# Sharing one-hot rows between VectorE and GpSimd, and loading expert numbers at the start of a tile's steps

**Profile.** One profiled execution on the slowest core, in us unless ns is written; L12 is line 12 of the kernel. 1 busy time (PEld: TensorE's weight loads), 2 busy tenths in 40 slices (PEclk: granted clock), 3 DMA queues, 4 the chain that ended last, 5 costly groups with the idle time before them and its releaser, 6 DMA issues.

```text
span 825.9 us, 15262 instructions
## 1 busy us (share of the span) xinstructions
PE 816.7 (99%) x4713; PEld 726.4 (88%) x4714; DVE 504.0 (61%) x984; ACT 422.9 (51%) x782; POOL 431.2 (52%) x362
## 2 busy tenths in 40 slices
PE   8999999999999999999999999999999999999998
PEld 7999999999999887888888888888889999999897
DVE  7988788988989885322222223223377865675564
ACT  3788888788877763111112112112156755555554
POOL 6855667877875246378969967759322020000000
PEclk9999999999999999999999999999999999999999
DMA  5546343353544029987535635344344021000101
GB/s 146 145 98 214 83 103 86 94 154 95 147 121 132 8 86 307 354 270 227 199 136 198 203 139 192 118 174 149 130 150 131 14 64 39 0 1 1 39 1 38
DMA packets 65872, 103.01 MB, mean 125 GB/s; under 512 B 19679, under 2 KB 28895, under 8 KB 65326
## 3 DMA queue, kind: packets, MB, share of 16 engines
q1 hardware_dynamic: 54942, 78.40, 30.8%
q10 hardware_dynamic: 7536, 13.18, 4.8%
q0 software_dynamic: 3360, 11.01, 4.6%
HBM read 73.82 MB, written 17.09 MB: 110 GB/s over the span
## 4 chain that ended last, share of the span: by engine, by line
PE 93%; DVE 4%; issue 1%; ACT 1%; POOL 0%; DMA 0%; DVEq 0%; ACTq 0%
PE ps L1872 6%; PE ps L1901 6%; PE ps L1902 6%; PE ps L1877 6%; PE ps L1873 6%; PE ps L1905 5%; PE ps L1682 5%; PE ps L1699 5%; PE ps L1648 4%; PE ps L1683 4%; PE ps L1701 4%; PE ps L1700 4%; PE ps L2010 4%; PE ps L2012 4%; PE ps L2011 4%; PE ps L1972 4%
## 5 line engine op out<-in xcount | busy, mean ns | idle before, releaser
L702 POOL TENSOR_TENSOR W<-stage,W 128x2048 fp32r<-128x2048 f32 x32 | 147.4, 4607 | 2.2
L1172 DVE TENSOR_REDUCE mx<-ps 128x1 f32<-128x384 f32 x225 | 122.6, 552 | 16.3 <-PE ps L1648 16.2
L912 ACT ACTIVATE ph<-ps 128x576 fp32r<-128x576 f32 x144 | 93.9, 652 | 47.9 <-PE ps L1683 46.6
L1196 DVE TENSOR_TENSOR pl__84<-ps,ph 128x576 fp32r<-128x576 f32 x144 | 107.9, 749 | 16.3 <-ACT ps L917 16.0
L917 ACT ACTIVATE ps<-ps 128x576 f32<-128x576 f32 x144 | 93.5, 650 | 0.0
L1005 ACT CAST hh<-ps 128x512 fp32r<-128x512 f32 x50 | 26.9, 590 | 118.6 <-PE ps L1885 113.2
L1699 PE MATMUL ps<-ph,vs 128*65 128x288 f32 x288 | 86.1, 299 | 0.5 <-ACT ot L860 0.2
L1682 PE MATMUL ps<-qat,kt 128*128 128x288 f32 x288 | 83.8, 306 | 1.2 <-DVE qbt L1189 0.8
L1701 PE MATMUL ps<-ph,vs 128*65 128x288 f32 x288 | 84.9, 295 | 0.0
L1700 PE MATMUL ps<-pl__84,vs 128*65 128x288 f32 x288 | 84.7, 294 | 0.0
L1872 PE MATMUL ps<-W,xh 128*128 (+1 forms) x200 | 80.3, 401 | 0.6 <-issue 0.5
(11 more groups left out here) (247 smaller groups left out, 1937.8 us busy)
## 6 DMA issues: line engine op xcount, KB each, us to landing
stage<-in_moe_w_dram SPq DMA_DIRECT2D x32, 1024.0 KB, 5.3
y_slots<-ys ACTq DMA_DIRECT2D x25, 256.0 KB, 2.2
x_slots<-ring SPq DMA_DIRECT2D x22, 256.0 KB, 4.7
xs<-x_slots ACTq DMA_DIRECT2D x22, 256.0 KB, 3.2
kn<-in_k_dram SPq DMA_DIRECT2D x16, 288.0 KB, 3.6
vn<-in_v_dram SPq DMA_DIRECT2D x16, 288.0 KB, 2.8
qat<-qbt SPq DMA_DIRECT2D x30, 144.0 KB, 2.5
k<-kt SPq DMA_DIRECT2D x15, 288.0 KB, 3.3
```

The source lines that it names most:

```text
L702: pl.tensor_tensor(W[:, slot, 1, part], stage[:, j % 2, :], W[:, slot, 0, part].bitcast(F32), ALU.subtract).then_inc(w_ready, 1)
L1172: ve.tensor_reduce(mx3[:, i:i + 1], ps[:, bank_of(("m", i)), 0:PIECE], AX_X, ALU.max).then_inc(m_ev, 1)
```

**Old kernel.**

- times of 3 runs: 826.2, 828.6, 829.12 us; median 828.6 us
- profiled execution: 827.65 us, span 825.9 us
- TensorE busy: 816.7 us, 99% of the span
- VectorE, ScalarE, GpSimd busy: 504.0 us (61%), 422.9 us (51%), 431.2 us (52%)
- TensorE on the chain that ended last: 93%
- TensorE busy from 360 to 540 us: 180.0 of 180 us
- TensorE's wait for the weights that VectorE splits (L1441): 0.15 us, at 324.47 us
- granted clock of TensorE: 0.999

**Task.**

```python
# attention: batch 2, 8 heads, 1152 keys, head_dim 64, queries pooled by 2
q_pool = q.reshape(B, H, S // 2, 2, D).mean(axis=3)
attn = softmax(q_pool @ k.transpose(0, 1, 3, 2) / sqrt(D))
x = (attn @ v).transpose(0, 2, 1, 3).reshape(1152, 512)

# experts: E = 8, F = 1024
noisy = x @ w_gate + log1p(exp(x @ w_noise)) * noise
top2 = indices of the two largest of noisy;  top2_w = softmax over the two
for e in range(E):
    for k in range(2):
        mask = top2[:, k] == e
        h = np.maximum(x[mask] @ w1[e], 0.0)
        out[mask] += top2_w[mask, k, None] * (h @ w2[e])

# dense pair: d_ff = 2048
h = out @ w_in
result = (h * np.cos(h)) @ w_out
```

**Patch.** Of the second batch's five one-hot rows with n=0, VectorE now makes the first two, right behind that batch's places, and GpSimd the other three. The second run of idle matmuls has 2 instead of 4. In a tile's steps the expert numbers of tile t and of tile t+1 are loaded into TensorE's registers at the beginning, ahead of the transposes of the hidden values; before, each was loaded ahead of the products that use it. The number of loads in a step stays the same.

```diff
--- before.py
+++ after.py
@@ -782,7 +782,7 @@
             share_of(NHEAD - 2)
 
             pool.wait_ge(place_done, 2)
-            for i in range(QC, RT):
+            for i in range(QC + 2, RT):
                 last = pl.tensor_scalar(row_of[:, 0, i, :], iota_p[:, :], place_f[:, 0, 0, i:i + 1], tok[:, i:i + 1],
                                         ALU.is_equal, ALU.mult)
             last.then_inc(rows0_done, 1)
@@ -1401,6 +1401,7 @@
             dve.wait_ge(rank_done, 2)
             select_first(1, ranks_at(RANK1)[:, 0, :], sel1)
             places(1, ranks_at(RANK1))
+            rows_of(range(QC, QC + 2))
 
             dve.wait_ge(rank_done, 3)
             then(ve.tensor_scalar(tiles_i[:, 0, :], ps[:, COUNTS, 0:E], 1.0, float(P - 1), ALU.max, ALU.add))
@@ -1816,7 +1817,7 @@
             pe.wait_ge(o_norm, NHEAD)
             warm(WARM_R)
             first_tile(1, sel1)
-            warm(WARM_R)
+            warm(WARM_R // 2)
             pe.wait_ge(slot_of_done, 1)
             pe.wait_ge(rows_done, 2)
             pe.wait_ge(rows0_done, 1)
@@ -1855,8 +1856,7 @@
                 e = nc.values_load(et_i[0:1, bass.ds(t, 1)], engines=[pe.engine], min_val=0, max_val=E - 1)
                 return e, e % 2
 
-            def hidden(t):
-                e, slot = slot_of(t)
+            def hidden(t, e, slot):
                 pe.wait_ge(xh_ev, t + 1)
                 if isinstance(t, int) and t == 0:
                     pe.wait_ge(xl_ev, 1)
@@ -1876,7 +1876,6 @@
                     for c in range(DC):
                         last = pe.matmul(ps[:, n, :], xl[:, c, :], w_of(c, 0), start=False, stop=(c == DC - 1))
                     last.then_inc(h_done, 1)
-                return e, slot
 
             def turn_h(t):
                 for n in range(2):
@@ -1886,8 +1885,7 @@
                                             hid[:, n * BANK + c * P:n * BANK + (c + 1) * P], ident[:, :])
                     last.then_inc(th_done, 1)
 
-            def expert_out(t):
-                e, slot = slot_of(t)
+            def expert_out(t, e, slot):
                 pe.wait_ge(hh_ev, 2 * t + 2)
                 at_least(pe, y_ev, t)
 
@@ -1929,21 +1927,24 @@
                 last.then_inc(ft_done, 1)
 
             def tile_steps(t, left=3):
+                this = slot_of(t)
+                if left >= 1:
+                    after = slot_of(t + 1)
                 turn_h(t)
                 if left >= 1:
-                    hidden(t + 1)
+                    hidden(t + 1, *after)
                 if left >= 2:
                     turn_x(t + 2)
                 if left == 0:
                     late_rows(0)
                     add_tokens(0)
                     add_tokens(1)
-                expert_out(t)
+                expert_out(t, *this)
                 if left == 0:
                     add_tokens(2)
                     late_rows(1)
 
-            hidden(0)
+            hidden(0, 0, 0)
             turn_x(1)
             pe.wait_ge(table_done, 1)
             tile_steps(0)
```

**Forecast.** TensorE was taken as the bound, busy 99% of the span where the change acts. Gains of 0.9 and 0.48 us, less up to 0.4, made 1.0 to 1.4 us, for 827.4 us, range 825.2 to 829.4.

**After the run.** About level: a run takes 0.28% less time than it did.

The changed kernel takes 825.54 us (median of 13; 824.65 to 826.26), the one before 827.27 us (median of 13; 826.2 to 829.46). The ratio is 0.9972, 95% interval 0.9964 to 0.998, so the change saves 2.3 us (0.28% of 827.27), with the interval from 1.7 to 3.0 us. The two medians are only 1.73 us apart, because the times before fall in two groups (8 of the 13 up to 827.37 us, 5 from 828.6 us on) and their median lies in the lower one; the means, 827.73 and 825.35 us, are 2.4 us apart. The profiled executions have spans of 825.9 and 822.9 us.

The account below looks back on a forecast made before the run.

Parts of the forecast that it names:

- the sum: Whole change: 0.9 us (table) plus 0.48 us (first tile's stall), less up to 0.4 us, giving 1.0 to 1.4 us gained.
- The table starts at 301.0 us: Table of slots: with GpSimd's rows, idle matmuls and VectorE's tile numbers ending close together, products start 0.9 us earlier.
- The first tile's stall of 0.48 us goes: First tile, before the second tile's first product: loading ahead of the transposes that wait for VectorE removes TensorE's 0.48 us.
- Part of it may be lost again in the wait for the second expert's weights: At 324.5 us: waiting for the second expert's weights may take back up to 0.4 us of the 0.48 us.
- In the loop I expect nothing: Loop steps: loads run 2.9 us ahead of their products, so two loads of 0.3 us still fit; no gain.
- the rival: Loop: two loads ahead of the transposes use up the sequencer's lead, 22 tiles lose 0.3 us each, about 834 us; slower: 0.05.

**Why the prediction was wrong.**

The forecast was 827.4 us, a gain of 1.0 to 1.4 us, with 0.9 for a change within 0.5%. The measured gain is 2.3 us, 0.28%: the side was right and it is within 0.5%, but the size was about half of what came, and a difference clear of the measurement was forecast as one lost in the spread of the times. The step that failed is the sum. It had no term for TensorE's clock, which was worth about 0.7 us, and it took up to 0.4 us off for a wait where something was gained. It was also set off from 828.6 us, the median of three times of which two belong to a slower group; the kernel before takes 827.27 us (median of 13), so the forecast of 827.4 us stood level with it and 1.9 us above the 825.54 us measured.

The main cause of the measured gain is three things together: the table of slots starts about 0.9 us earlier, TensorE no longer stands for a register load in the first tile's step (0.55 us), and TensorE's clock no longer falls to half right behind the table, which in the kernel before cost about 1.6 us in some 4 of 10 executions. The last of these wasn't in the forecast at all.

1. **The table starts at 301.0 us: right.** Shared rows and two idle matmuls fewer were to bring it there. It started at 301.07 instead of 301.90, set by the two idle matmuls, with VectorE's tile numbers (300.70) and ScalarE's rows (300.88) close behind. With these two edits alone, and the loads left, the kernel took 826.48 us, and 827.4 us is what the kernel before takes at the full clock: 0.9 us. With the rows alone the table started at 301.45, so half of it needs the two idle matmuls gone.

2. **The first tile's stall of 0.48 us goes: right, and complete.** The stall stood ahead of the second tile's first product. The first step fell from 13.15 to 12.60 us (12.67 in a second profile). With only the next tile's load moved the step was 12.75 us, with only this tile's 13.14 us.

3. **"Part of it may be lost again in the wait for the second expert's weights": wrong.** The trace put 0.15 us at 324.47 down to the weights that VectorE splits. The register load ahead of it had run from 322.60 to 323.76, 1.15 us instead of the usual 0.30, behind which the product had to wait for its issue. The weights weren't what it waited for: with rows and idle matmuls changed alone, the same product began 0.17 us ahead of the end of that split. It was a second stall of the same kind. So the earlier loads gained here as well: the second step fell from 12.68 to 12.26 us in the profiled pair. In a second profile of the kernel before it was 12.28 us; it is a matter of how long that one load happens to take.

4. **"In the loop I expect nothing": the rival is out, the rest half settled.** The strongest way to the other side was that two loads in a row use up the sequencer's lead, for 834 us. With each load done twice, four in a row, the kernel took 825.4 us. But the steps also became 0.04 us shorter, 0.85 us in the profiled pair. At the full clock all six profiles with a load moved have 12.253 us and all six with late loads 12.293 us, also where the rows were the old ones; of five profiles with the lowered clock, loads early or late, three have 12.293 and two 12.253 us. TensorE doesn't wait there; the 512-column products behind the loads stand 0.23 us apart and a few ns closer after. Why, and whether each execution has it, isn't shown: with loads moved, the old rows and six idle matmuls the median was only 0.15 us under that of the kernel before at the full clock.

5. **The sum left the clock out, and that is the step that failed most.** The three times before, 826.2, 828.6 and 829.12 us, were read as spread. By all that the later series show they are two groups: in four series with the clock of each execution, 41 of 92 executions of the kernel before have a mean granted clock of 0.998 or less, and their medians lie 1.4 to 1.9 us above those of the rest. The profiled execution happened to be one with the full clock. With the loads alone moved, one profile shows the fall: right behind the table, for the expert products from about 305.1 to 308.5 us, which then stand 0.43 us apart instead of 0.23. What goes ahead of it is the wait for GpSimd's rows and the table's short products (26 columns). Changing only the number of idle matmuls moved the share from 10 of 11 executions with none (829.29 us) to 12 of 29 with four and none of 11 with six (827.32 us). Whether the short products have a part in it no run tests. The change ends the wait, and none of its 13 executions had the lower clock, nor any of 11 with the shared rows and two idle matmuls fewer alone. In the mean this is worth 41/92 of 1.6 us, 0.7 us.

Together: 0.9 us for the table, 0.7 us for the loads (with the loads alone, executions at the full clock took 826.66 against 827.40 us), and 0.7 us for the clock: 2.3 us. The second of these is the least sure: in another series, with six idle matmuls beside the moved loads, the difference at the full clock was only 0.15 us. That the three add up to the measured gain doesn't prove each. The 3.0 us between the two profiled spans are another sum: they hold nothing of the clock, but 0.42 us of one long register load, and 0.26 us in the dense pair that a second profile of the kernel before doesn't have either.

That the changed kernel still needs its two idle matmuls was seen by taking them out: 9 of 12 executions had the lower clock, and the median rose to 827.19 us.

The Trainium skill's page "TensorE: Matmul & The Clock Gate" (Why this matters for your kernels) warns of long pauses between bursts of matmuls, behind which the clock is back at its lower level. The traces here agree in kind but not in length: a wait of 0.2 us ahead of the table stood before the fall in some executions.

**What to carry to other kernels.**

Where times of one kernel fall in two groups, look at the mean granted clock of each execution before calling it spread; an edit that shortens a pause of TensorE can be worth more in the rarer, slower group than on the path that the one profile shows. Idle matmuls ahead of a wait should last until it ends and no longer: count them again whenever the wait moves. Load registers that select an operand ahead of any semaphore wait that doesn't need them, since behind such a wait the whole latency of the load can be bare (0.48 us here); and where a short wait stands beside a register load, check whether it is the load's, whatever it is put down to.

**What the runs showed of the hardware that wasn't expected.**

- A register load of TensorE's sequencer from the on-chip memory takes 0.30 us mostly, but 0.5 to 1.6 us at times, above all in the first 60 us of the expert stage, where the DMA share is about 0.9: 1.15 us at 322.6 in the kernel before, with a DMA share of 0.91 from 312 to 330 us; 0.96 and 0.78 us, both hidden, after; the longest, 1.56 us, at 358.4 us with the loads moved alone.
- With a wait of 0.20 to 0.23 us at the table, one and the same kernel kept or lost the full clock from execution to execution, and one lowered stretch cost 1.6 us.
- A loop in which TensorE never waits had two lengths of step, 12.293 and 12.253 us, each kept to a few ns for some twenty steps, but for single ones of up to 0.2 us more.
